# An MLP pair on one core: token tiles of 512 and 256 in place of 384, written out, with the low halves of x in x's own place

### Which function is being tuned?

```python
def _moe_ref(x, w_in, w_out):
    h = x @ w_in
    g = np.where(h >= 1, h, np.where(h <= -1, 0.0, (h + 1) ** 2 / 4))
    return g @ w_out

def _moe2_ref(x, w_in, w_out):
    h = x @ w_in
    g = h * (1.0 / (1.0 + np.exp(-h)))
    return g @ w_out

x = attention(q, k, v, M_prev, z_prev, beta)   # (2304, 512)
x = _moe_ref(x, moe_w_in, moe_w_out)
out = _moe2_ref(x, moe2_w_in, moe2_w_out)
```

### What does the change do?

The tiles become four of 512 tokens and one of 256, in both layers, and all loops over tiles are written out. The low parts of x have no buffer of their own: `xlo` lies over X, and each element takes the place of the one that it comes from. In layer 2, `down` has four output blocks of 128 tokens in a full tile and two in the last, through the same two staging slots. All weights of layer 2 are split by GpSimd alone.

```diff
-    TT = 384
-    TILES = TOK // TT
-    SUB = TT // P
+    TT = 512
+    T0 = list(range(0, TOK, TT))
+    TN = [min(TT, TOK - t0) for t0 in T0]
+    TILES = len(T0)
...
-        X = sb("X", [P, KC, TOK])
+        own = ExitStack()
+        X = sb("X", [P, KC, TOK], where=own)
+        own.close()
+        xlo = sb("xlo", [P, KC, TOK], F32R)
...
-        xparts = sb("xparts", [P, 2, 2, KC, TT], F32R)
-        xhi, xlo = xparts[:, :, 0], xparts[:, :, 1]
+        xhi = sb("xhi", [P, 2, KC, TT], F32R)
...
@@ gpsimd: split_part
-                if layer == 1 and f < LENT:
-                    pool.wait_ge(w_hi2, 2 * f + half + 1)
-                else:
-                    nc.gpsimd.tensor_copy(W[f][:, 2 * half, :], stage[:, u % 3, :]).then_inc(w_hi, 1)
-                    pool.wait_ge(w_hi, u + 1 if layer == 0 else u + 1 - 2 * LENT)
+                nc.gpsimd.tensor_copy(W[f][:, 2 * half, :], stage[:, u % 3, :]).then_inc(w_hi, 1)
+                pool.wait_ge(w_hi, u + 1)
...
@@ scalar: layer 2's results (vector has m = 1 and 3, or 0 of the last tile)
+            def second_out(tile):
+                if tile == TILES - 1:
+                    act.wait_ge(g_free, 2 * TILES * FC)
+                    nc.scalar.copy(stage[:, 0, :], ps[:, 5, :]).then_inc(acc_act, 1)
                     return
                 for m in (0, 2):
+                    turn = (T0[tile] // P + m) // SLOTS
+                    act.wait_ge(acc_full, TILES * (KC - 1) + tile * (KC - 1) + m + 1)
+                    if turn:
+                        act.wait_ge(o_free[0], 16 * turn)
+                    nc.scalar.copy(ostage[:, 0, :], ps[:, 4 + m, :]).then_inc(acc_act, 1)
...
@@ vector: split_x
+            def split_x(layer, tile, k_):
+                tok = slice(T0[tile], T0[tile] + TN[tile])
+                dve.wait_ge(xhi_done, (TILES * layer + tile) * KC + k_ + 1)
+                nc.vector.tensor_tensor(xlo[:, k_, tok], X[:, k_, tok],
+                                        xhi[:, (TILES * layer + tile) % 2, k_, 0:TN[tile]].bitcast(F32),
+                                        ALU.subtract).then_inc(xlo_done, 1)
...
@@ tensor
+            def up(layer, tile, f):
+                t, cols = TILES * layer + tile, slice(0, TN[tile])
+                tok = slice(T0[tile], T0[tile] + TN[tile])
                 pe.wait_ge(w_split, (layer * FC + f + 1) * 2)
                 if f == 0:
+                    pe.wait_ge(xlo_done, (t + 1) * KC)
+                pe.wait_ge(h_free, t * FC + f + 1)
                 for k_ in range(KC):
+                    last = three(ps[:, f % H_BANKS, cols], W[f][:, 0, k_ * P:(k_ + 1) * P],
+                                 W[f][:, 1, k_ * P:(k_ + 1) * P], xhi[:, t % 2, k_, cols], xlo[:, k_, tok],
                                  k_ == 0, k_ == KC - 1)
...
+            def first_down(tile, f):
+                slot, cols = f % SLOTS, slice(0, TN[tile])
+                pe.wait_ge(glo_done, tile * FC + f + 1)
+                for d in range(KC):
+                    if f == 0:
+                        pe.wait_ge(acc_act if d < ACCS else acc_dve, tile * ACCS + d % ACCS + 1)
+                    last = three(ps[:, 4 + d, cols], W[f][:, 2, d * P:(d + 1) * P], W[f][:, 3, d * P:(d + 1) * P],
+                                 ghi[:, slot, cols], glo[:, slot, cols], f == 0, f == FC - 1)
...
+            def second_down(tile, f):
+                slot, blocks = f % SLOTS, TN[tile] // P
+                pe.wait_ge(glo_done, (TILES + tile) * FC + f + 1)
+                for m in range(blocks):
...
+            steps = [(layer, tile, f) for layer in range(2) for tile in range(TILES) for f in range(FC)]
+            AHEAD = 2
+            for layer, tile, f in steps[:AHEAD]:
+                up(layer, tile, f)
+            for n, (layer, tile, f) in enumerate(steps):
+                if n + AHEAD < len(steps):
+                    up(*steps[n + AHEAD])
                 if layer == 0:
+                    first_down(tile, f)
                 else:
+                    second_down(tile, f)
```

More of the change, by code:

```diff
@@ L36, in build @@
     MAIN = FULL * P
-    assert 2 * D == P and PAIRS == KC and TILES % 2 == 0 and TAIL == D and FULL == 4
+    assert 2 * D == P and PAIRS == KC and TN[-1] == 2 * P and TAIL == D and FULL == 4
     def tri(m):
@@ L170, in build @@
         DONE1 = ACCS * (TILES + 1)
-        LENT = FC - 2
-        w_hi2 = sem("w_hi2")
-        act_passed = sem("act_passed")
         parts = [(layer, f, half) for layer in range(2) for f in range(FC) for half in range(2)]
@@ L259, in _, with store @@
                 sp.dma_start(dst, src).then_inc(w_in[1][u % 3], 16)
[L261 to L264, removed]
-                else:
[L266 to L280, removed]
+            def store(tile, m):
+                u = T0[tile] // P + m
+                if m % 2 or TN[tile] < TT:
+                    sp.wait_ge(acc_dve, DONE1 + 2 * tile + m // 2 + 1)
+                else:
+                    sp.wait_ge(acc_act, DONE1 + 2 * tile + m // 2 + 1)
+                sp.dma_start(out[u * P:(u + 1) * P], ostage[:, u % SLOTS, :]).then_inc(o_free[u % SLOTS], 16)
+            for tile in range(TILES):
+                for m in range(TN[tile] // P - (tile == TILES - 1)):
+                    store(tile, m)
+            sp.wait_ge(acc_act, DONE1 + 2 * (TILES - 1) + 1)
             sp.dma_start(out[TOK - P:TOK, :], stage[:, 0, :]).then_inc(o_last, 16)
             for slot in range(SLOTS):
-                sp.wait_ge(o_free[slot], 16 * (1 + TILES * SUB // SLOTS - slot))
+                sp.wait_ge(o_free[slot], 16 * (TOK // P // SLOTS - slot))
             sp.wait_ge(o_last, 16)
@@ L301, in split_part @@
                 if layer == 1 and half == 0:
-                    pool.wait_ge(g_free, SLOTS + (TILES - 1) * FC + f + 1)
+                    pool.wait_ge(g_free, (TILES - 1) * FC + f + 1)
                 landed(pool, u)
-                if layer == 1 and f < LENT:
-                    pool.wait_ge(w_hi2, 2 * f + half + 1)
-                else:
-                    nc.gpsimd.tensor_copy(W[f][:, 2 * half, :], stage[:, u % 3, :]).then_inc(w_hi, 1)
-                    pool.wait_ge(w_hi, u + 1 if layer == 0 else u + 1 - 2 * LENT)
+                nc.gpsimd.tensor_copy(W[f][:, 2 * half, :], stage[:, u % 3, :]).then_inc(w_hi, 1)
+                pool.wait_ge(w_hi, u + 1)
                 nc.gpsimd.tensor_tensor(W[f][:, 2 * half + 1, :], stage[:, u % 3, :],
@@ L413, in phi_part_2 @@
                 nc.scalar.activation(phie[p % 2][:], phir[p % 2][:], ACT.Exp, scale=-1.0).then_inc(phi_part, 1)
-            def split_x(parity, tok, k_):
-                nc.scalar.copy(xhi[:, parity, k_, :], X[:, k_, bass.ds(tok, TT)]).then_inc(xhi_done, 1)
+            def split_x(layer, tile, k_):
+                t0, n = T0[tile], TN[tile]
+                nc.scalar.copy(xhi[:, (TILES * layer + tile) % 2, k_, 0:n], X[:, k_, t0:t0 + n]).then_inc(xhi_done, 1)
             def exps(p, c):
@@ L495, in _, with chain @@
                     exps(p + 1, 8)
[L498 to L502, removed]
+            def chain(layer, tile, f):
+                n = (TILES * layer + tile) * FC + f
+                a = act_t[:, f % SLOTS, 0:TN[tile]]
                 if layer == 0:
@@ L508, in chain @@
                     act.wait_ge(glo_done, n - 1)
-                    nc.scalar.activation(a, ps[:, f % H_BANKS, 0:TT], ACT.Sigmoid).then_inc(a_act, 1)
+                    nc.scalar.activation(a, ps[:, f % H_BANKS, 0:TN[tile]], ACT.Sigmoid).then_inc(a_act, 1)
                 act.wait_ge(h_free, n + H_BANKS + 1)
[L511 to L522, removed]
+                if n >= SLOTS:
+                    act.wait_ge(g_free, n + 1 - SLOTS)
@@ new lines, in chain, with first_out @@
+                nc.scalar.copy(ghi[:, f % SLOTS, 0:TN[tile]], a).then_inc(ghi_done, 1)
+            def first_out(tile):
+                for d in range(ACCS):
+                    act.wait_ge(acc_full, tile * (KC - 1) + d + 1)
+                    nc.scalar.copy(X[:, d, T0[tile]:T0[tile] + TN[tile]], ps[:, 4 + d, 0:TN[tile]]).then_inc(acc_act, 1)
+            def second_out(tile):
+                if tile == TILES - 1:
+                    act.wait_ge(g_free, 2 * TILES * FC)
+                    nc.scalar.copy(stage[:, 0, :], ps[:, 5, :]).then_inc(acc_act, 1)
@@ L523, in tile_out @@
                     return
                 for m in (0, 2):
[L525 to L560, removed]
@@ L564, in _ @@
             for layer in range(2):
-                with act.Fori(0, TILES // 2 - 1) as it:
-                    body(layer, it, False)
-                body(layer, TILES // 2 - 1, True)
+                for tile in range(TILES):
+                    last = tile == TILES - 1
+                    for f in range(FC):
+                        if f + 1 < FC:
+                            chain(layer, tile, f + 1)
+                        elif not last:
+                            chain(layer, tile + 1, 0)
```

(149 more changed lines are left out.)

### Where does the old version spend its time?

The page is one execution under the profiler, slowest core; times in us unless marked ns, Lnnn a source line. Parts: engine busy times, 40 slices in busy tenths (PEclk is TensorE's granted clock), DMA queues, the critical chain, the costliest instruction groups (busy, mean ns, idle before and its releaser), DMA issues.

```text
span 1018.7 us, 16406 instructions
## 1 busy us (share of the span) xinstructions
PE 1004.4 (99%) x6256; PEld 922.5 (91%) x6256; DVE 494.6 (49%) x1063; ACT 413.3 (41%) x935; POOL 274.5 (27%) x276
## 2 busy tenths in 40 slices
PE   6999999999999999999999999999999999999998
PEld 5777777789999999999999999999999999999997
DVE  6999999856344444443544433323223233232222
ACT  5888888733233232332333553223223232232222
POOL 7999999878200000000000564000000000000000
PEclk8999999999999999999999999999999999999999
DMA  5555555322100000000000341000000000000000
GB/s 172 152 156 149 153 155 150 101 71 84 42 1 1 1 0 0 0 0 0 1 1 1 114 134 53 1 21 12 1 32 0 0 31 0 31 1 1 32 1 32
DMA packets 30204, 48.02 MB, mean 47 GB/s; under 512 B 3264, under 2 KB 13504, under 8 KB 30144
## 3 DMA queue, kind: packets, MB, share of 16 engines
q1 hardware_dynamic: 27584, 38.81, 12.6%
q0 software_dynamic: 2560, 8.39, 2.9%
HBM read 42.47 MB, written 4.72 MB: 46 GB/s over the span
## 4 chain that ended last, share of the span: by engine, by line
PE 98%; DVE 0%; DMA 0%; ACT 0%; issue 0%; POOL 0%; SPq 0%; POOLq 0%
PE ps L921 26%; PE ps L920 26%; PE ps L919 26%; PE ps L811 4%; PE ps L885 4%; PE ps L786 4%; PE ps L860 2%; PE ps L873 2%; PE ps L798 1%; PE ps L853 1%; PE ps L836 1%; PE ps L844 1%; PE ps L846 0%; DMA qraw<-in_qT 0%; DVE qlo L581 0%
## 5 line engine op out<-in xcount | busy, mean ns | idle before, releaser
L921 PE MATMUL ps<-xparts,W 128*128 128x384 f32 x768 | 257.8, 336 | 0.0
L919 PE MATMUL ps<-xparts,W 128*128 128x384 f32 x768 | 257.6, 335 | 0.0
L920 PE MATMUL ps<-xparts,W 128*128 128x384 f32 x768 | 257.2, 335 | 0.0
L725 DVE TENSOR_TENSOR glo<-act_t,ghi 128x384 fp32r<-128x384 f32 x192 | 110.9, 577 | 220.9 <-ACT ghi L512 220.9
L512 ACT CAST ghi<-act_t 128x384 fp32r<-128x384 f32 x192 | 98.7, 514 | 230.1 <-PE ps L921 211.7
L309 POOL TENSOR_TENSOR W<-stage,W 128x512 fp32r<-128x512 f32 x64 | 83.0, 1306 | 324.8 <-ACT W L558 321.7
L919 PEld LDWEIGHTS ps<-xparts,W 128*128 128x128 f32 x768 | 144.2, 188 | 4.2
L920 PEld LDWEIGHTS ps<-xparts,W 128*128 128x128 f32 x768 | 144.2, 188 | 4.1
L921 PEld LDWEIGHTS ps<-xparts,W 128*128 128x128 f32 x768 | 144.1, 188 | 0.0
L919 PE MATMUL ps<-ghi,W 128*128 128x384 f32 x384 | 128.3, 334 | 0.0
L920 PE MATMUL ps<-glo,W 128*128 128x384 f32 x384 | 128.3, 334 | 0.0
(11 more groups left out here) (104 smaller groups left out, 1377.0 us busy)
## 6 DMA issues: line engine op xcount, KB each, us to landing
qraw<-in_qT SPq DMA_DIRECT2D x16, 320.0 KB, 3.1
vn<-in_vN SPq DMA_DIRECT2D x16, 320.0 KB, 5.7
kraw<-in_kT SPq DMA_DIRECT2D x16, 288.0 KB, 2.8
qn<-in_qN SPq DMA_DIRECT2D x16, 288.0 KB, 3.1
zb<-in_zN SPq DMA_DIRECT2D x32, 144.0 KB, 3.6
out_x<-ostage SPq DMA_DIRECT2D x17, 256.0 KB, 2.0
stage<-in_moe_w_in POOLq DMA_DIRECT2D x16, 256.0 KB, 4.7
stage<-in_moe_w_out POOLq DMA_DIRECT2D x16, 256.0 KB, 3.8
```

The costliest lines, as they stand in the source:

```text
L725: nc.vector.tensor_tensor(glo[:, f % SLOTS, :], a, ghi[:, f % SLOTS, :].bitcast(F32), ALU.subtract).then_inc(glo_done, 1)
L919: nc.tensor.matmul(dst, w_lo_, x_hi_, start=first, stop=False)
L920: nc.tensor.matmul(dst, w_hi_, x_lo_, start=False, stop=False)
L921: return nc.tensor.matmul(dst, w_hi_, x_hi_, start=False, stop=last)
```

### What were the times without the change?

| | |
|---|---|
| time, median of 3 | 1020.38 us (1020.25 to 1020.48) |
| profiled execution | 1020.54 us, span 1018.7 us |
| granted TensorE clock | 0.997 over the span, 1.00 in every stretch of 20 us from 200 to 1000 us |
| busy: TensorE / its weight load | 1004.4 us (99%) / 922.5 us (91%) |
| busy: VectorE / ScalarE / GpSimd | 494.6 / 413.3 / 274.5 us |
| chain that ended last | PE 98% |
| first matmul of the MLP / start of the last one | 214.00 us / 1015.09 us |
| mean of `glo` on VectorE / `ghi` on ScalarE, 128x384 | 577 ns / 514 ns |

### Faster or slower?

New time over old: 0.9985, so close to no change.

The changed kernel takes 1018.49 us against 1020.35 us for the one before: ratio 0.9985, 95% interval 0.9979 to 0.9991. The prediction was 1013.5 us, between 1009 and 1021. So it is faster, as forecast, and inside that range, but by 1.9 us where 6.9 were forecast.

A forecast was written before the change was run, and what follows sets the result against it. TensorE was taken to bound both layers, never idle from 214 to 1015 us. Fewer, wider matmuls save 7.7 us, with 1 us allowed for stalls: 1013.5 us predicted, 8 in 10 between 1009 and 1021.

The forecast's parts named there:

- wider matmuls: Both layers: 3456 matmuls of 384 columns become 2304 of 512 and 576 of 256; 600.9 us become 593.2, 7.7 less.
- 1 us allowed for stalls: Small tiles: 1 us for short steps against the VectorE and ScalarE chain, and layer 2's four results through two staging slots.
- layer 2's down: The 864 matmuls of 512 columns in layer 2's down were said to stay as they were.
- the chain through VectorE and ScalarE: 256 tile: costs nearly as much as TensorE's 2.9 us step in layer 1; TensorE's two-step lead should hide most.
- GpSimd's splitting stays off the path: Layer 2's weights: GpSimd needs about 4 us for each f, layer 2's first tile takes 5.5 us for each.
- the price of a 512 column matmul: Up and layer 1's down: 1536 matmuls at 0.2267 us in layer 1, 768 at 0.229 us in layer 2.
- The strongest way to the other side: All 2304 matmuls of 512 columns cost 0.2311 us, nothing gained, stalls 1 to 3 us, about 1023 us; slower 0.12.
- the low halves in X's place cost nothing: Up's matmuls: reading x's low parts from X's place was said to add no time.
- A matmul costs its columns and about 13 ns: Matmuls at 2.4 GHz: 512 columns are 0.2133 us alone, 384 are 0.160, each plus about 13.3 ns; 256 estimated at 0.120.

### Why was the prediction right in direction and wrong in size?

The forecast was 6.9 us less: 7.7 us from wider matmuls, less 1 us allowed for stalls (the last 0.2 us have no term). Measured were 1.9 us less, 1018.49 against 1020.35 us. Two causes of about equal size took the gain: TensorE stalls in layer 1's last tile, 5.4 us, and a matmul of up costs more than forecast, 5.2 us in all. A third term, layer 2's down, which the forecast left as it was, gave 3.4 us back.

**The first cause: the 256 wide tile stands at the end of layer 1, where GpSimd splits layer 2's weights, and TensorE loses 5.4 us there.** The 576 matmuls of 256 columns took 73.65 us; with GpSimd's work on layer 2's weights left out, or with the small tile moved to layer 1's middle and nothing left out, they took 68.21 us, and the kernel 1012.9 us instead of 1018.5. The step that failed is the allowance of 1 us for the short steps. The forecast had the chain through VectorE and ScalarE cost nearly as much as TensorE's step of 2.9 us. That is so when GpSimd rests: VectorE's step with a split in it then takes 3.02 us. In that tile GpSimd works almost without a break, and VectorE's operations with two inputs from SBUF took 0.87 to 1.77 us instead of 0.43 to 0.69, so in the four steps with a split VectorE's step was 4.36 us against TensorE's 2.85. In the kernel before, layer 1's last tile had steps of 4.16 us and ScalarE took part in the splitting; `glo` took 0.56 us there, and TensorE did not wait.

The Trainium skill, page "SBUF — State Buffer", section "Who interferes with whom", states that a VectorE instruction with two SBUF inputs contends with a GpSimd instruction that reads SBUF, and one with at most one such input, outside its two-port modes, does not. This trace agrees: the operations that read PSUM and one SBUF tile kept 0.42 us beside GpSimd.

It takes three things together: short steps, the splits of x in them, and the splitting of weights beside them. Without the four splits of x in that tile the kernel took 1012.9 us although VectorE's `glo` was slower still (1051 ns on average). With GpSimd idle, the same short steps and the same splits made no stall. With the small tile in the middle, the last tile has wide steps of 5.5 us, and splits of x of 1.79 us beside GpSimd made none either. With the old sharing of the weights between ScalarE and GpSimd put back, the kernel still took 1017.1 us and 4.2 us of the stall stayed, now as a wait for ScalarE's queue, in which copies of weights stood and waited in part for their transfers. So "GpSimd's splitting stays off the path" was right for when the weights are ready and wrong for what it does to VectorE.

**The second cause: the price of a 512 column matmul was right for layer 1's down and wrong for up.** Down came out at 0.2267 us, as forecast; up at 0.2312 us, where 0.2267 (layer 1) and 0.229 (layer 2) were forecast: 355.2 us instead of 350.0. The strongest way to the other side had put 0.2311 us on all of them; that held for up (1536 matmuls) and not for layer 1's down (768). Here the sentence that failed is "the low halves in X's place cost nothing". X begins the memory, and the weights, the high parts and the halves of g stand behind a column of 4 bytes. With the low parts in a buffer behind that column too (one execution), up took 0.2267 us a matmul. With the low parts in X's place, but the column moved to the end, up took 348.4 us instead of 355.2, and the kernel 1012.17 us instead of 1018.49. What in the memory or in TensorE makes the difference is open: that the relation of the places decides is shown, why is not. The Trainium skill, page "SBUF — State Buffer", section "Specifications (TRN2)", speaks of 16-byte lines in SBUF with a penalty for each crossing to a new one. Down had all its operands behind the column and paid nothing, so a shift of them all is not what costs here.

**One term erred the other way.** Layer 2's down was left at 0.2311 us a matmul; it fell to 0.2272, 196.3 us instead of 199.7. The changed kernel's trace shows where: behind ups of 512 columns twelve matmuls of down take 2.72 us, 0.2267 each, and behind the last tile's ups of 256 columns six take 1.39 us, 0.231 each. Their stationary operands stand 2048 bytes apart from one place to the next in both tiles, so it goes with the narrower matmuls ahead of them. The price of 0.2311 us had been read behind ups of 384 columns, and those are now 512 wide. Why narrower matmuls ahead cost something is open.

**What was right, and what was luck.** TensorE sets the time, and the sum of starts is the time of the MLP: 801.3 us before, 799.3 after, a difference of 2.0 us for 1.9 measured. A matmul costs its columns and about 13 ns, so fewer and wider ones are cheaper: 0.2267 us for 512 columns as forecast, 0.118 for 256 where 0.120 was forecast. But that the kernel came out faster at all rests in part on luck: without the 3.4 us that layer 2's down gave back, the MLP's sum would be 802.7 us, more than before. Without its stall the MLP would have gained 7.4 us, and the kernel with the small tile in layer 1's middle is 7.4 us faster than the one before (1012.89 against 1020.27 us). Both cures together were not run; if they add up, the kernel would take about 1018.5 - 5.6 - 6.3 = 1006.6 us, an estimate.

### What carries over to other kernels?

Where tiles are unequal, place the short one where the helping engines rest: read the chain's durations in the stretch where the short steps will stand, with what GpSimd does beside them, and compare the chain's step with TensorE's, not its busy share. When a buffer is moved or laid over another, look at how its start stands to the operands that a matmul reads with it, and put odd small columns behind everything else. Check a price per matmul for each pair of operands and for what runs ahead of it, as up and down of the same width differed by 2%, and so did downs behind wide and behind narrow ups.

### What did the hardware show beyond that?

- Moving a column of 4 bytes a partition to the end of the memory made the kernel 6.3 us faster (1012.17 against 1018.49 us), by 1536 matmuls at 0.2268 instead of 0.2312 us.
- VectorE beside a GpSimd almost without breaks: 1.77 us for a 512 column subtraction that takes 0.69 us alone, 0.87 or 1.55 us for one of 256 columns that takes 0.43 us.
- It goes both ways: GpSimd's copy of 512 columns took 1.07 us instead of 0.61 behind such a VectorE subtraction. With the small tile in layer 1's middle, a VectorE subtraction that began 0.01 us ahead of GpSimd's kept its 0.69 us, and GpSimd's took 1.83 us instead of 1.29.
- Matmuls of 512 columns in layer 2's down: 0.2267 us each behind an up of 512 columns, 0.231 each behind one of 256, with the operands in the same places.
- In the run with the low part in a buffer of its own, TensorE was idle for 5.7 us before the MLP. The granted clock, as a share of 2.4 GHz, then fell towards 1.2 GHz: mean 0.71 from 214 to 220 us and 0.83 from 220 to 230, and 512 column matmuls began 0.43 us apart at first instead of 0.227. From 230 us it was 1.00 again.

```profile
220.01 0.76 PE L895 MATMUL ps<-xhi,W 128*128 128x512 f32 x1 [5.68 <-issue]
220.57 0.63 PE L896 MATMUL ps<-xlo,W 128*128 128x512 f32 x1
221.00 0.63 PE L897 MATMUL ps<-xhi,W 128*128 128x512 f32 x1
```
